# Adding the two value parts before the back transposes, in heads 0 to 13

## The diff under test

In heads 0 to 13 the two parts are added before the back transposes. OS gets a third plane. The first half (c = 0) is copied to OS[:, 0] as before, and two DMAs move its rows: 0 to 63 to rows 0 to 63 of OS[:, 1], and 64 to 127 to rows 0 to 63 of OS[:, 2]. For the second half ScalarE makes two copies of 64 rows, OT[0:64] to rows 64 to 127 of OS[:, 1] and OT[64:128] to rows 64 to 127 of OS[:, 2]. GpSimd adds the planes (`join`, 128 x 384) into OC, which lies in the second plane of OL2. Three transposes turn OC, ScalarE copies them to OL2[:, 0], and one GpSimd multiplication of 128 x 384 (`finish_joined`) scales them into X. Heads 14 and 15 keep two units "back" each. The unit "back" of head h - 2 stands in slot 1 of head h, and the reciprocals of the sums (`invert`) in slot 3 of the head behind.

```diff
@@ -68,6 +68,9 @@
 SCALES = tuple(FIRST + 8 + 4 * i for i in range(4))
 
 
+JOINED = NH - 2
+
+
 def schedule():
 
 
@@ -79,14 +82,10 @@
             units.append(("bits", 1, 0))
         if h + 2 < NH and t == 4:
             units.append(("bits", h + 2, 0))
-        if 0 < h < NH - 2 and t == 3:
+        if h > 1 and t == 1:
+            units.append(("back", h - 2, 0))
+        if h == NH - 1 and t == 5:
             units.append(("back", h - 1, 0))
-        if 1 < h < NH - 1 and t == 1:
-            units.append(("back", h - 2, 1))
-        if h >= NH - 2 and t == 5:
-            units.append(("back", h - 1, 0))
-        if h == NH - 1 and t == 2:
-            units.append(("back", h - 2, 1))
         p = n - PVLAG
         pv = (p // QT, p % QT // HALF, p % HALF) if p >= 0 else None
         slots.append((n, n - LAG if n >= LAG else None, pv, units))
@@ -138,10 +137,8 @@
     halfpi = put("halfpi", [P, 1])
     tail = used[0] + 4 * 2 * DM
     OL2 = put("OL2", [P, 2, HALF, P], F32, tail - 4 * 2 * DM)
-    OS2 = put("OS2", [P, HALF, D])
-    used[0] = tail
-    tail = used[0]
-    OS = put("OS", [P, 2, HC])
+    OS = put("OS", [P, 3, HC])
+    OC = OL2[:, 1].rearrange("p j d -> p (j d)")
     un_at = used[0]
     UN = put("UN", [P, 2, DM])
     region = used[0]
@@ -559,6 +559,12 @@
                     sp.dma_start(QM[D:D + NM, b, c].bitcast(F32), MR[row:row + NM].bitcast(F32)).then_inc(s_mask, 16)
                     sp.dma_start(KM[D:D + NM, b, c].bitcast(F32), MR[row + NM:row + 2 * NM].bitcast(F32)).then_inc(s_mask, 16)
 
+            def move_across(h):
+                sp.wait_ge(emptied["pv"], 2 * h + 1)
+                sp.wait_ge(s_join, h)
+                sp.dma_start(OS[0:D, 1], OS[0:D, 0]).then_inc(s_across, 16)
+                sp.dma_start(OS[0:D, 2], OS[D:P, 0]).then_inc(s_across, 16)
+
             load_qk(0)
             sp.dma_start(E[:, NE - 1, :], qk[NH]).then_inc(s_turned, 16)
             load_qk(1)
@@ -572,6 +578,8 @@
                 if h + 2 < NH:
                     load_qk(h + 2)
                 move_in(h)
+                if h > 1:
+                    move_across(h - 2)
                 move_mask(h)
                 if h + 1 < NH:
                     load_v(h + 1)
@@ -637,17 +645,34 @@
                 pool.wait_ge(s_mask, 64 * (h - 1))
                 nc.gpsimd.tensor_scalar(MR[:], MB[0:MC], paired[:, 0:1], paired[:, 1:2], ALU.is_gt, ALU.mult).then_inc(s_mr, 1)
 
+            def join(h):
+                pool.wait_ge(emptied["pv"], 2 * (h + 1))
+                pool.wait_ge(s_beside, h + 1)
+                pool.wait_ge(s_across, 32 * (h + 1))
+                if h:
+                    pool.wait_ge(s_ring, done["back", h - 1, 0])
+                nc.gpsimd.tensor_tensor(OC, OS[:, 1], OS[:, 2], ALU.add).then_inc(s_join, 1)
+
+            def finish_joined(h):
+                st = slice(h * QT % NSTAT, h * QT % NSTAT + QT)
+                row = (h // H) * QT
+                pool.wait_ge(emptied["back"], h + 1)
+                pool.wait_ge(s_inv, 2 * (h + 1))
+                nc.gpsimd.tensor_tensor(X[:, row:row + QT, (h % H) * D:(h % H + 1) * D].rearrange("p (c j) d -> p j c d", c=2),
+                                        OL2[:, 0].rearrange("p j (c d) -> p j c d", c=2),
+                                        einv[:, st].rearrange("p (c j) -> p j c", c=2).unsqueeze(3).to_broadcast([P, HALF, 2, D]),
+                                        ALU.mult).then_inc(s_x, 2)
+
             def finish(h, i):
                 half = 2 * h + i
                 st = slice((half * HALF) % NSTAT, (half * HALF) % NSTAT + HALF)
                 row = (h // H) * QT + i * HALF
-                pool.wait_ge(emptied["back"], half + 1)
-                if half:
-                    pool.wait_ge(s_x, half)
-                nc.gpsimd.tensor_tensor(OS2[:], OL2[:, i, :, 0:D], OL2[:, i, :, D:P], ALU.add).then_inc(s_sum, 1)
-                pool.wait_ge(s_sum, half + 1)
+                pool.wait_ge(emptied["back"], nth["back", h, i])
+                pool.wait_ge(s_x, half)
+                nc.gpsimd.tensor_tensor(OL2[:, i, :, 0:D], OL2[:, i, :, 0:D], OL2[:, i, :, D:P], ALU.add).then_inc(s_sum, 1)
+                pool.wait_ge(s_sum, half - 2 * JOINED + 1)
                 pool.wait_ge(s_inv, 2 * (h + 1))
-                nc.gpsimd.tensor_tensor(X[:, row:row + HALF, (h % H) * D:(h % H + 1) * D], OS2[:],
+                nc.gpsimd.tensor_tensor(X[:, row:row + HALF, (h % H) * D:(h % H + 1) * D], OL2[:, i, :, 0:D],
                                         einv[:, st].unsqueeze(2).to_broadcast([P, HALF, D]), ALU.mult).then_inc(s_x, 1)
 
             def split_v(h):
@@ -776,29 +801,28 @@
             split_v(0)
             for slot, (tile, et, pv, us) in enumerate(slots):
                 h, t = divmod(slot - 1, QT)
+                if slot and t == 0 and 1 < h < NH:
+                    join(h - 2)
                 if slot and t == 0 and h + 2 < NH:
                     scale_q(h + 2)
                 if slot and t == 0 and 0 < h < NH - 1:
                     mask_rows(h + 1)
                 if slot and t == 0 and h + 2 < NH:
                     split_top(h + 2)
-                if (h, t) == (NH - 1, 0):
-                    finish(NH - 3, 0)
-                if slot and t == 2:
-                    if h > 1 and h != NH - 1:
-                        finish(h - 2, 1)
-                if (h, t) == (NH - 1, 3):
-                    finish(NH - 3, 1)
+                if slot and t == 2 and 1 < h < NH:
+                    finish_joined(h - 2)
                 if (h, t) == (NH, 1):
                     finish(NH - 2, 0)
+                if (h, t) == (NH, 2):
+                    finish(NH - 2, 1)
                 if (h, t) == (NH, 2):
                     token_part(FRONT, KEPT, False)
                     token_part(FRONT, KEPT, True)
                     even_part()
                     odd_part()
                     even_low_part()
-                if slot and t == 3 and h and h not in (NH - 2, NH - 1):
-                    finish(h - 1, 0)
+                if (h, t) == (NH, 3):
+                    finish(NH - 1, 0)
                 if slot and t == 4 and h + 1 < NH:
                     split_v(h + 1)
                 if (h, t) in ((9, 5), (10, 5), (11, 5)):
@@ -943,9 +967,19 @@
                 if pv is not None and pv[2] == HALF - 1:
                     h, c, _ = pv
                     act.wait_ge(s_pv, 2 * h + c + 1)
-                    if h:
-                        act.wait_ge(s_ring, done["back", h - 1, c])
-                    nc.scalar.activation(OS[:, c, :], OT, ACT.Copy).then_inc(emptied["pv"], 1)
+                    if h < JOINED and c:
+                        if h:
+                            act.wait_ge(s_join, h)
+                        nc.scalar.activation(OS[D:P, 1], OT[0:D], ACT.Copy).then_inc(s_beside, 1)
+                        nc.scalar.activation(OS[D:P, 2], OT[D:P], ACT.Copy).then_inc(emptied["pv"], 1)
+                    else:
+                        if h > JOINED:
+                            act.wait_ge(s_ring, done["back", h - 1, c])
+                        elif c:
+                            act.wait_ge(s_join, h)
+                        elif h:
+                            act.wait_ge(s_across, 32 * h)
+                        nc.scalar.activation(OS[:, c, :], OT, ACT.Copy).then_inc(emptied["pv"], 1)
                 if tile is not None:
                     t = tile % NSTAT
                     act.wait_ge(s_sb, 2 * (tile + 1))
@@ -967,8 +1001,10 @@
                         nc.scalar.activation(MB[:], ring(unit_no[u])[0:MP, 0:HC], ACT.Copy).then_inc(emptied["bits"], 1)
                     elif kind == "back":
                         act.wait_ge(s_ring, done[u])
-                        if h:
-                            act.wait_ge(s_sum, nth[u] - 2)
+                        if h > JOINED:
+                            act.wait_ge(s_sum, i + 1)
+                        elif h and i == 0:
+                            act.wait_ge(s_x, 2 * h)
                         nc.scalar.activation(OL2[:, i], blocks(ring(unit_no[u])[:, 0:HC]), ACT.Copy).then_inc(emptied["back"], 1)
                     elif kind == "s1" and i < HALF:
                         half_high(0, i)
@@ -1185,9 +1221,13 @@
                             nc.tensor.matmul(bank[0:MC, 0:HC], PJ[:, c, 0:MC], TOPL[:, h % 3, halved[c]], start=False, stop=False)
                         last = nc.tensor.matmul(bank[0:MP, 0:HC], PJ[:, 1, :], TOPH[:, h % 3, halved[1]], start=False, stop=True)
                 elif kind == "back":
-                    pe.wait_ge(emptied["pv"], 2 * h + i + 1)
+                    if h < JOINED:
+                        pe.wait_ge(s_join, h + 1)
+                    else:
+                        pe.wait_ge(emptied["pv"], 2 * h + i + 1)
+                    turned = OC if h < JOINED else OS[:, i]
                     for j in range(HALF):
```

(23 more changed lines are left out.)

## The computation

```python
mask = q_bucket[:, :, :, None] == k_bucket[:, :, None, :]
scores = np.where(mask, scale * np.matmul(q, k.transpose(0, 1, 3, 2)), -1000000000.0)
scores = scores - np.max(scores, axis=-1, keepdims=True)
attn = np.exp(scores)
attn = attn / (np.sum(attn, axis=-1, keepdims=True) + 1e-09)
attn_out = np.matmul(attn, v).astype(np.float32)
...
x = np.ascontiguousarray(attn_out.transpose(0, 2, 1, 3)).reshape(B, S, H * D)
x = _moe_ref(x=x, **moe_kwargs)          # FFT real part, layer norm, two-layer MLP
return _moe2_ref(x=x, **moe2_kwargs)     # angles, two token mixings, channel mixing
```

## Baseline

| | before |
|---|---|
| median of 3 runs | 711.29 us (711.1 to 711.71) |
| profiled execution, own time | 714.56 us |
| its span | 712.8 us |
| busy, TensorE matmul (PE) | 701.6 us, 98% |
| busy, VectorE (DVE) | 405.8 us, 57% |
| busy, ScalarE (ACT) | 336.5 us, 47% |
| busy, GpSimd (POOL) | 325.8 us, 46% |
| granted TensorE clock | 0.998 |

### Its profile

The page is one execution under the profiler, slowest core; times in us unless marked ns, Lnnn a source line. Parts: engine busy times, 40 slices in busy tenths (PEclk is TensorE's granted clock), DMA queues, the critical chain, the costliest instruction groups (busy, mean ns, idle before and its releaser), DMA issues.

```text
span 712.8 us, 10752 instructions
## 1 busy us (share of the span) xinstructions
PE 701.6 (98%) x3730; PEld 604.6 (85%) x3730; DVE 405.8 (57%) x825; ACT 336.5 (47%) x680; POOL 325.8 (46%) x315
## 2 busy tenths in 40 slices
PE   7999999999999998999999999999999999999998
PEld 4999999999999887888888888888888888888887
DVE  6999999999999577242121221212424566845443
ACT  5999999999999463232111111111232534222111
POOL 6788888899989687453000000110044545211100
PEclk9999999999999999999999999999999999999999
DMA  6566445435341224130000001010012120000002
GB/s 184 136 172 174 118 129 147 110 100 152 95 123 32 60 60 117 56 88 21 1 1 0 1 1 44 33 49 1 1 44 89 45 67 16 1 29 16 16 30 88
DMA packets 41352, 47.18 MB, mean 66 GB/s; under 512 B 16118, under 2 KB 29268, under 8 KB 41300
## 3 DMA queue, kind: packets, MB, share of 16 engines
q1 hardware_dynamic: 37860, 42.37, 20.7%
q0 software_dynamic: 3296, 4.09, 2.5%
q10 hardware_dynamic: 144, 0.05, 0.0%
HBM read 29.23 MB, written 3.15 MB: 45 GB/s over the span
## 4 chain that ended last, share of the span: by engine, by line
PE 91%; POOL 3%; DVE 3%; issue 2%; DMA 0%; ACT 0%; POOLq 0%; DVEq 0%; ACTq 0%
PE PS L1079 21%; PE PS L1081 20%; PE PS L1080 20%; PE PS L1172 8%; PE PS L1224 4%; PE PS L1223 4%; PE PS L1242 4%; PE PS L1243 4%; PE PS L1334 1%; PE PS L1190 1%; DVE X L1450 1%; PE PS L1259 1%; PE PS L1185 1%; POOL OS L647 1%; DMA const<-in_projb_dram 0%
## 5 line engine op out<-in xcount | busy, mean ns | idle before, releaser
L1628 DVE SCALAR_TENSOR_TENSOR HL<-PS,HH 128x512 fp32r<-128x512 f32 x48 | 33.1, 690 | 157.3 <-ACT HH L1065 157.3
L1065 ACT ACTIVATE HH<-PS 128x512 fp32r<-128x512 f32 x48 | 28.7, 598 | 186.8 <-PE PS L1081 186.8
L954 ACT ACTIVATE E<-PS,bias,factor 128x768 f32<-128x768 f32 x96 | 95.5, 995 | 10.5 <-DVE factor L1476 6.0
L1482 DVE TENSOR_TENSOR ETL<-PS,ETH 128x384 fp32r<-128x384 f32 x192 | 97.2, 548 | 0.2 <-ACT ETH L941 0.2
L1473 DVE TENSOR_REDUCE negmax<-PS 128x1 f32<-128x768 f32 x96 | 90.8, 946 | 8.6 <-PE PS L1224 8.5
L941 ACT ACTIVATE ETH<-PS 128x384 fp32r<-128x384 f32 x192 | 84.1, 493 | 0.9 <-PE PS L1172 0.5
L1172 PE MATMUL PS<-ident,E 128*128 128x128 f32 x576 | 79.8, 273 | 0.5 <-DVE ETL L1482 0.3
L1079 PE MATMUL PS<-W2H,HH 128*128 128x512 f32 x192 | 75.4, 393 | 1.9 <-DVE HL L1628 1.9
L1079 PE MATMUL PS<-UTH,W 128*128 128x512 f32 x192 | 75.7, 394 | 0.0
L1081 PE MATMUL PS<-W2H,HL 128*128 128x512 f32 x192 | 75.4, 393 | 0.0
L1080 PE MATMUL PS<-W2L,HH 128*128 128x512 f32 x192 | 75.3, 392 | 0.0
(11 more groups left out here) (216 smaller groups left out, 1535.9 us busy)
## 6 DMA issues: line engine op xcount, KB each, us to landing
RAW<-in_moe_w_ch_dram SPq DMA_DIRECT2D x32, 256.0 KB, 2.8
QK<-in_qk_dram SPq DMA_DIRECT2D x16, 384.0 KB, 4.1
VR<-in_v_dram SPq DMA_DIRECT2D x16, 192.0 KB, 2.7
QM<-TOPH SPq DMA_DIRECT2D x15, 192.0 KB, 2.8
KM<-TOPL SPq DMA_DIRECT2D x15, 192.0 KB, 3.1
TOPL<-QM SPq DMA_DIRECT2D x15, 192.0 KB, 3.2
TOPH<-TOPH SPq DMA_DIRECT2D x15, 192.0 KB, 3.4
out_dram<-fin SPq DMA_DIRECT2D x11, 256.0 KB, 2.0
```

What stands on the lines that cost most here:

```text
L954: nc.scalar.activation(E[:, tile % NE, :], s_bank(tile)[:, 0:S], ACT.Exp, bias=bias[:, t:t + 1], scale=factor[:, t:t + 1], accum_out=esum[ ...
L1482: nc.vector.tensor_tensor(ETL[where], blocks(ring(unit_no[kind, h, t])[:, 0:HC]), ETH[where].bitcast(F32), ALU.subtract).then_inc(emptied[ ...
```

## A guess before measuring

TensorE was taken as the bound: 14 x 0.33 = 4.6 us go if nothing else binds; 3.5 to 4.6 us counted, less a little for GpSimd, gave 711.3 - 3.8 = 707.5 us, range 705.8 to 711.0.

## Measured

New time over old: 0.9968, so close to no change.

In the first comparison, ten runs each, the changed kernel took 709.84 us (707.94 to 710.83) and the kernel before 711.71 us (710.42 to 715.08): ratio 0.9968, 95% interval 0.9957 to 0.9979. In a second comparison on another occasion the same two gave 709.66 us and 712.01 us, ratio 0.9974 (0.9960 to 0.9988). The change is worth about 2 us, half of the 3.8 us that were forecast.

The account below looks back on a forecast made before the run.

Parts of the forecast that it names:

- What TensorE is spared: On TensorE's chain of waits, one unit "back" of 0.33 us goes from each of 14 heads, 4.6 us in all.
- ScalarE can follow, but only just: ScalarE, idle 0.74 us a head, can just follow a head 0.33 us shorter; 0.25 to 0.33 us a head arrives.
- The strongest way to the other side: ScalarE's extra 0.49 us in slot 4 costs 0.16 us a head, +2.2 us, 713.5 us; slower by over 0.2%: 0.10.
- The two row transfers delay the mask's by 1 to 2 us, which I expect to fit: On their queue the two row DMAs stand ahead of the mask's and delay them 1 to 2 us, expected to fit.
- its trade: GpSimd gives four half-size passes for two of 128x384, about 1.0 us each.
- a loss there: In the late heads, where GpSimd is full, a little of the 3.5 to 4.6 us gain is lost.

## Afterwards

### Why the prediction was half right

**What TensorE is spared: right.** The three transposes that each head saves were priced by the chain of waits, at 0.33 us together, and not by their busy rows. That is what they are worth: with ScalarE's extra copy taken away as well, a head fell from 13.81 to 13.47 us.

**"ScalarE can follow, but only just": wrong, and the main cause of the result.** The prediction set ScalarE's mean idle time, 0.74 us a head, against the 0.33 us to be saved, and counted 0.25 to 0.33 us a head. The head became 0.19 us shorter (13.81 to 13.62 us). Splitting the copy of the second half by rows made two copies of 0.49 us out of one, in the slot that also has the copy of the mask bits. The prediction counted these extras, but judged them by the mean idle time. In the trace this late work holds back ETH (ScalarE's copy of the transposed exponentials) in the next slot, VectorE stands idle for 0.23 us before it can compute the rest of them (ETL), and VectorE, which takes 2.11 us a plain slot to TensorE's 2.08, carries the delay along until TensorE's transposes wait for the PSUM bank, 0.11 to 0.15 us a head. With the second 64-row copy left out from head 1 on, the head took 13.47 us and both waits were gone. So ScalarE's extra copy costs 0.14 to 0.15 us a head, 1.8 to 2 us over 13 heads. That is read from the length of the heads: the kernel's median moved by 0.85 us, which is within the intervals. Part of the rest was taken by three late heads of up to 13.82 us (see the section on the hardware).

**The strongest way to the other side** (ScalarE's extra 0.49 us delays the exponentials and the release of the value product's bank, and each head loses 0.16 us, to 713.5 us) **named the right engine and slot.** No such delay shows in the chain. The delay went by ETH, VectorE and the bank of the transposed exponentials, and it ate part of the gain instead of all of it.

**"The two row transfers delay the mask's by 1 to 2 us, which I expect to fit": wrong in one early head.** In the early head where the wait fell, the mask's transfers were issued 1.6 us later than before, as forecast, but only 0.7 us of that went away with the order on the queue; the rest comes by a path that the prediction doesn't have, GpSimd's new addition ahead of its work on the mask. The slack was not checked where the tables are loading. There the last mask transfer took 5.3 us to land and the scores waited 1.4 us (0.6 us in a second trace). With the row transfers issued behind the mask's this wait was gone, and 12 heads took 1.1 to 1.4 us less, 0.4 us of the 1.1 for another reason.

**GpSimd: its trade was taken as even, and it paid.** The forecast said two passes of 1.0 us for four half-size ones. They took 1.02 and 0.83 us instead of 2 x (0.60 + 0.51) = 2.2 us. In the heads I count it as worth nothing, as GpSimd stood idle there for other engines (in the changed kernel 12.6 us in ten heads, until the value product was made), but behind the last value loads GpSimd sets the end until the first MLP: from its last split of V to its last scaling into X it took 28.9 us instead of 29.9. The stage up to the first MLP became 0.8 us shorter. This is read from the chains of waits and was not tried by itself. The prediction didn't count this stage by itself; it expected a loss there.

**The sum.** For the first trace: 0.35 us in the second head, 12 x 0.19 = 2.3 us in the next twelve, less about 1.5 us in the two heads around the mask's wait and 0.1 us elsewhere, and 0.8 us behind the heads: 1.8 us, against 1.9 us between the medians (711.71 and 709.84 us). The forecast of 3.8 us was twice that, and the measured median lies inside the range of 705.8 to 711.0 us because the range was drawn to hold a loss of most of the gain. That it came to lie inside is partly luck: of the 4.3 us that 13 heads save, the two delays that were thought to fit took over 3 us, and 0.8 us came back in a stage where a loss was expected.

### What to carry to other kernels

Where three engines are each over 90% busy, an engine's mean idle time does not say that it can follow a faster one. Look at the slot in which the change puts its work, and follow who is waiting for the instruction behind it. Splitting a copy out of PSUM by rows doubles its cost: here 64 rows of 384 columns took 0.49 us, as 128 rows did. A small transfer that someone waits for goes ahead of new ones on its queue, above all while large loads are under way.

### What the runs showed of the hardware

An operation of VectorE on 128 x 6 elements in SBUF (the addition in `invert`, 0.16 us alone) that starts while a GpSimd operation runs ends only just behind that operation. Beside the multiplication that runs from 154.20 to 155.03 us it started at 154.33 and ended at 155.06. In the second trace of the changed kernel it started at 155.18 us, met a subtraction of GpSimd from 154.36 to 156.20 us, and ended at 156.24, at 1.06 us; the three heads around it took 0.45 us more than three others. In the kernel before one reached 1.88 us behind the heads. In all six traces every one of 0.19 us and more ends 0.02 to 0.04 us behind a GpSimd operation; two that began within 0.03 us of one kept their 0.16 us. Not every VectorE operation is held up: the reciprocal of the same 128 x 6 elements, right behind it, kept its 0.19 us beside GpSimd operations, and those that read PSUM or one element a row keep their times in the heads (0.55, 0.95, 0.21, 0.14 us). "SBUF — State Buffer" of the Trainium skill, section "Who interferes with whom", has it that VectorE and GpSimd share a pair of ports under an exclusive lock, which a tensor_scalar between SBUF operands can need in its two-port mode and a reduction never needs, and that the later of the two waits in full. The ends, 0.02 to 0.04 us behind GpSimd's, agree with it. With the second 64-row copy left out, three late heads were 0.35, 0.04 and 0.31 us longer than the others, each time 0.21 us less than the excess of the `invert` ahead of them. That these heads are longer for this reason was read from the trace and not tried by moving `invert`.

Large operations meet too. In the trace of the kernel before, behind the heads, a VectorE addition of 128 x 514 elements took 6.69 us beside GpSimd operations that followed each other, and 0.67 us at its shortest; TensorE waited 1.94 us for VectorE, and the granted clock was then 0.50 for 2.8 us. From the first to the last tile of the MLP's hidden layer this trace is 3.8 us longer than the two of the changed kernel, where none of this happened.

"DMA: Bandwidth & Descriptors" of the Trainium skill, section "Queues, rings and completion order", says that each engine takes the descriptors of one queue in their order. The trace goes along with it: with the row transfers behind the mask's, at the same bytes, the wait for the mask went away. It doesn't single it out, as SyncE also issues them one by one: the two row transfers alone held it from 55.05 to 56.49 us before it came to the mask's.

Left open is why the start, before anything of the change acts, takes 18.4 to 18.7 us in three traces (one of them that of the kernel before, which has only this one) and 19.8 to 19.9 us in the three others. The two traces with the change in them that began early (one without the second 64-row copy, one with the row transfers behind the mask's) gave some of it back in the next head, which took 14.09 and 13.98 us instead of 13.5, with 0.4 and 0.3 us of waiting for the mask. The variation may be a part of the spread of some 2 us between runs of one kernel.
